# First expert layer with W1's blocks as the stationary operand, and W1 loaded once per slot

## The diff under test

In the product x W1 the operands change places: the stationary operand is now a 128x128 block of W1 and the moving one is turned x, 128 columns, so that the product comes out turned. 24 matmuls of 128 columns replace 6 of 512. The eight transposes of hidden on TensorE and their three copies on VectorE go; ReLU on ScalarE writes straight into `hid_t`. The transposes of the previous slot's output move between the two halves of x W1. W1 is no longer loaded per expert but by SyncE for every slot, whole (1536 KB), into the buffer of the slot's parity, when x W1 of the slot before the previous user is done; slot 1's load starts at the head of the stage. W2 of experts 2 to 7 is loaded in two halves from GpSimd's queue. W1 of expert 1 is no longer loaded during the attention.

```diff
-            for e in range(2):
-                load_expert(sp, io["w1"], io["w2"], e, keep["w1s"], keep["w2s"], keep["s_w"][e], keep["s_w"][e])
+            load_w1(sp, io["w1"], 0, keep["w1s"][:, 0, :, :], keep["s_slot"][0])
+            for e in range(2):
+                sp.dma_start(keep["w2s"][:, e, :, :], io["w2"][e, :, :].rearrange("(m p) n -> p m n", p=P)
+                             ).then_inc(keep["s_w"][e], 16)
...
@@ first_layer, sync
-            for e in range(2, E):
-                done = sp.value_load(last_slot[0:1, e - 2:e - 1], min_val=1, max_val=SLOTS)
-                sp.wait_ge(s_o, done + CREDIT)
...
+            def body(i, q, turn):
+                expert = sp.value_load(slot_expert[0:1, bass.ds(i + 1, 1)], min_val=0, max_val=E - 1)
+                if not (isinstance(i, int) and i == 0):
+                    sp.wait_ge(s_h, 2 * i + CREDIT)
+                load_w1(sp, io["w1"], expert, w1s[:, 1 - q, :, :], s_slot[1 - q])
+            last = loop(sp, body)
...
@@ gpsimd
+            for e in range(2, E):
+                done = pool.value_load(last_slot[0:1, e - 2:e - 1], min_val=1, max_val=SLOTS)
+                pool.wait_ge(s_o, done + CREDIT)
+                pool.sem_inc(s_turn, 1)
+                for k in range(2):
+                    half = slice(k * (KF // 2), (k + 1) * (KF // 2))
+                    pool.dma_start(w2s[:, e % 2, half, :], io["w2"][e, k * (FF // 2):(k + 1) * (FF // 2), :].rearrange(
+                        "(m p) n -> p m n", p=P)).then_inc(s_w2, 16)
+                    pool.wait_ge(s_w2, 32 * (e - 2) + 16 * (k + 1))
+                pool.sem_inc(s_expert, 1)
@@ scalar
-                    act.activation(hid[:, 512 * g:512 * g + 512], p_h[g][:, :], ACT.Relu).then_inc(s_relu, 1)
+                    act.activation(hid_t[:, half * g:half * (g + 1), :], p_h[g][:, :, :], ACT.Relu).then_inc(s_relu, 1)
@@ vector
-                for k in range(NP):
-                    dve.wait_ge(s_ht, NP * i + k + 1 + CREDIT)
...
-                    dve.tensor_copy(hid_t[:, PARTS[k][0]:PARTS[k][-1] + 1, :], p_ht[k][:, :, :]).then_inc(s_htev, 1)
@@ tensor
-                pe.wait_ge(s_expert, expert + 1 + CREDIT)
+                pe.wait_ge(s_slot[q], 16 * (turn + 1))
                 pe.wait_ge(s_xtev, i + 1 + CREDIT)
                 for g in range(2):
+                    if g == 1 and not first:
+                        y_transposes(i - 1, 1 - q)
                     pe.wait_ge(s_relu, 2 * i + CREDIT)
-                    for a in range(KD):
-                        ins = pe.matmul(p_h[g][:, :], x_t[:, q, a, :],
-                                        w1s[:, bass.ds(half, 1), a, 512 * g:512 * g + 512].rearrange("p o f -> p (o f)"),
-                                        start=(a == 0), stop=(a == KD - 1))
+                    for m in range(KF // 2):
+                        for a in range(KD):
+                            f = (KF // 2 * g + m) * P
+                            ins = pe.matmul(p_h[g][:, m, :], w1s[:, q, a, f:f + P], x_t[:, q, a, :],
+                                            start=(a == 0), stop=(a == KD - 1))
                     ins.then_inc(s_h, 1)
                 if not first:
-                    y_transposes(i - 1, 1 - q)
-                pe.wait_ge(s_htev, NP * i + CREDIT)
-                for k, part in enumerate(PARTS):
-                    pe.wait_ge(s_relu, 2 * i + part[-1] // 4 + 1 + CREDIT)
-                    for m in part:
-                        ins = pe.transpose(p_ht[k][:, m - part[0], :], hid[:, m * P:(m + 1) * P], ident[:, :])
-                    ins.then_inc(s_ht, 1)
-                if not first:
                     router(i - 1)
+                pe.wait_ge(s_expert, expert + 1 + CREDIT)
                 pe.wait_ge(s_y, i + CREDIT)
                 for m in range(KF):
-                    for k, part in enumerate(PARTS):
-                        if m == part[0]:
-                            pe.wait_ge(s_htev, NP * i + k + 1 + CREDIT)
+                    if m % (KF // 2) == 0:
+                        pe.wait_ge(s_relu, 2 * i + m // (KF // 2) + 1 + CREDIT)
```

More of the change, by code:

```diff
@@ L36, with load_w1 @@
 TE = CAP // P
-def load_expert(eng, w1, w2, e, w1s, w2s, s_w1, s_w2):
-    eng.dma_start(w1s[:, e % 2, :, :], w1[e, :, :].rearrange("(a p) f -> p a f", p=P)).then_inc(s_w1, 16)
-    eng.dma_start(w2s[:, e % 2, :, :], w2[e, :, :].rearrange("(m p) n -> p m n", p=P)).then_inc(s_w2, 16)
+def load_w1(eng, w1, expert, to, signal):
+    eng.dma_start(to, w1[bass.ds(expert, 1), :, :].rearrange("o (a p) f -> p (o a) f", p=P)).then_inc(signal, 16)
 class Semaphores:
@@ L91, in shared @@
                               ("steps", [P, NT], F32), ("iota_s", [P, SLOTS], F32),
-                              ("slot_expert", [P, SLOTS], I32), ("slot_row", [P, SLOTS + 1], I32),
+                              ("slot_expert", [P, SLOTS + 1], I32), ("slot_row", [P, SLOTS + 1], I32),
                               ("last_slot", [P, E], I32), ("pad_row", [P, E], I32), ("count", [P, E], F32),
@@ L126, in plan_slots @@
     chain(dve.tensor_scalar(which[:, :], which[:, :], float(E - 1), None, ALU.min))
-    chain(dve.tensor_copy(slot_expert[:, :], which[:, :]))
+    chain(dve.tensor_copy(slot_expert[:, 0:SLOTS], which[:, :]))
     chain(dve.tensor_tensor(pick[:, :, :], by_expert(which), by_slot(iota8), ALU.is_equal))
@@ L350, in _ @@
             const(pool.memset(zeros[:, :], 0.0))
-            pool.wait_ge(s_const, 23)
+            const(pool.memset(keep["slot_expert"][:, SLOTS:SLOTS + 1], E - 1))
+            pool.wait_ge(s_const, 24)
             pool.memset(keep["steps"][:, 0:1], -1.0).then_inc(s_const, 1)
@@ L359, in _ @@
             const(pool.tensor_scalar(keep["cand_0"][:, :], keep["cand_n"][:, :], 1.0 / 16, 1.0, ALU.mult, ALU.subtract))
-            pool.wait_ge(s_const, 25)
+            pool.wait_ge(s_const, 26)
             pool.wait_ge(s_shape, 3)
@@ L363, in _ @@
                 const(pool.tensor_copy(keep["fold"][32 * a:32 * a + 32, :], ident[32 * a:32 * a + 32, 32 * a:32 * a + E]))
-            pool.wait_ge(s_const, 28)
+            pool.wait_ge(s_const, 29)
             def decay_r(t):
@@ L402, in _ @@
             act.wait_ge(s_shape, 3)
-            act.wait_ge(s_const, 28)
+            act.wait_ge(s_const, 29)
             act.dma_start(io["y_rows"][NT * P:, :].rearrange("(s p) d -> p s d", p=P),
@@ L647, in _ @@
                     dve.wait_ge(s_shape, 3)
-                    dve.wait_ge(s_const, 28)
+                    dve.wait_ge(s_const, 29)
                 if 0 <= t + 1 < NT:
@@ L1036, in route_any @@
     return {"sync": on_sync, "gpsimd": on_gpsimd, "scalar": on_scalar, "vector": on_vector, "tensor": on_tensor}
-PARTS = range(0, 2), range(2, 4), range(4, KF)
 def first_layer(nc, sb, ps, sem, io, keep):
@@ L1045, in first_layer @@
     logits, tokens = keep["logits"], keep["tokens"]
-    w1s, w2s, s_w = keep["w1s"], keep["w2s"], keep["s_w"]
+    w1s, w2s, s_w, s_slot = keep["w1s"], keep["w2s"], keep["s_w"], keep["s_slot"]
     x_in = sb("x_in", [P, 2, ROW], F32)
     x_t = sb("x_t", [P, 2, KD, P], F32)
-    hid = sb("hid", [P, FF], F32)
     hid_t = sb("hid_t", [P, KF, P], F32)
@@ L1060, in first_layer @@
     p_xt, p_back = p_turn[:, 0:HD].rearrange("p (a n) -> p a n", a=KD), p_turn[:, HD:HD + E]
-    p_h = [ps("p_h0", [P, 512]), ps("p_h1", [P, 512])]
-    p_ht = [ps(f"p_ht{i}", [P, len(part), P]) for i, part in enumerate(PARTS)]
+    p_h = [ps("p_h0", [P, KF // 2, P]), ps("p_h1", [P, KF // 2, P])]
     p_o = ps("p_o", [P, HD])
@@ L1077, in first_layer @@
     s_relu = sem("f_relu")
-    s_ht = sem("f_ht")
-    s_htev = sem("f_htev")
+    s_w2 = sem("f_w2", False)
     s_o = sem("f_o")
@@ L1094, in first_layer @@
     PAIRS = (SLOTS - 1) // 2
-    NP = len(PARTS)
     def loop(eng, body):
@@ L1115, in _ @@
                 sp.sem_inc(signal, CREDIT)
+            def body(i, q, turn):
[4 more added lines that the diff above has]
+            last = loop(sp, body)
+            sp.sem_inc(s_init, 1)
+            for k in range(2):
+                sp.wait_ge(s_slot[k], 16 + 8 * last)
+                sp.sem_inc(s_init, 1)
+        @block.gpsimd
+        def _(pool):
             for e in range(2):
-                sp.wait_ge(s_w[e], 32)
-                sp.sem_inc(s_expert, 1)
+                pool.wait_ge(s_w[e], 16)
+                pool.sem_inc(s_expert, 1)
             for e in range(2, E):
-                done = sp.value_load(last_slot[0:1, e - 2:e - 1], min_val=1, max_val=SLOTS)
-                sp.wait_ge(s_o, done + CREDIT)
[L1124 to L1135, removed]
+                done = pool.value_load(last_slot[0:1, e - 2:e - 1], min_val=1, max_val=SLOTS)
+                pool.wait_ge(s_o, done + CREDIT)
+                pool.sem_inc(s_turn, 1)
+                for k in range(2):
+                    half = slice(k * (KF // 2), (k + 1) * (KF // 2))
```

(17 more changed lines are left out.)

## What the kernel has to compute

```python
def _moe_ref(x, expert_emb, tau, w1, w2):            # after the attention
    logits = normed(x) @ normed(expert_emb).T / tau
    expert_idx = np.argmax(logits, axis=1)
    gate_w = softmax(logits)[np.arange(N), expert_idx]
    for e in range(E):
        mask = expert_idx == e
        h = np.maximum(x[mask] @ w1[e], 0.0)
        out[mask] = gate_w[mask, None] * (h @ w2[e])
    return out

def _moe2_ref(x, w_gate, w1, w2):                    # then the second layer
    # greedy assignment by sorted logits of x @ w_gate, 384 tokens to an expert
    ...
        out[mask] = np.maximum(x[mask] @ w1[e], 0.0) @ w2[e]
```

## The kernel as it stood

| what | value |
|---|---|
| time, median of 3 (lowest to highest) | 903.93 us (901.32 to 905.47) |
| the profiled execution: its own time, its span | 904.15 us, 902.4 us |
| PE busy | 830.1 us (92%) |
| PEld / DVE / ACT / POOL busy | 523.5 / 464.6 / 319.6 / 113.5 us |
| DMA moved | 104.75 MB, mean 116 GB/s |
| first expert layer, first to last x W1 matmul | 204.1 to 542.4 us |

### One profiled run, no edit

One profiled execution on the slowest core, in us unless ns is written; L12 is line 12 of the kernel. 1 busy time (PEld: TensorE's weight loads), 2 busy tenths in 40 slices (PEclk: granted clock), 3 DMA queues, 4 the chain that ended last, 5 costly groups with the idle time before them and its releaser, 6 DMA issues. The chain is left out here.

```text
span 902.4 us, 16489 instructions
## 1 busy us (share of the span) xinstructions
PE 830.1 (92%) x5456; PEld 523.5 (58%) x5457; DVE 464.6 (51%) x1340; ACT 319.6 (35%) x808; POOL 113.5 (13%) x133
## 2 busy tenths in 40 slices
PE   5999999929999999999999995289999999999996
PEld 4888888714555555555555553145565555556663
DVE  7699999643444434443434445746547273652100
ACT  3678778713344334433344331011211111121120
POOL 4124333320000000000000000001020210202101
PEclk9999999968999999999999997579999999999999
DMA  9445655831143324152432110135144150526100
GB/s 299 127 149 185 203 171 181 323 137 28 47 147 105 105 63 129 35 175 70 131 121 80 35 29 15 71 97 175 57 145 149 54 175 18 175 105 217 65 18 28
DMA packets 60352, 104.75 MB, mean 116 GB/s; under 512 B 4473, under 2 KB 42241, under 8 KB 60289
## 3 DMA queue, kind: packets, MB, share of 16 engines
q1 hardware_dynamic: 46272, 76.44, 25.7%
q0 software_dynamic: 4608, 14.31, 4.8%
q10 hardware_dynamic: 9408, 13.18, 4.3%
HBM read 86.02 MB, written 17.89 MB: 115 GB/s over the span
## 5 line engine op out<-in xcount | busy, mean ns | idle before, releaser
L1334 PE MATMUL p_o<-w2s,hid_t 128*128 x432 | 156.8, 497 | 0.0
L1309 PE MATMUL p_h<-w1s,x_t 128*128 x324 | 146.2, 601 | 0.9 <-DVE x_t L1225 0.9
L1771 PE MATMUL p_gh<-g_t,w1s 128*128 128x384 f32 x384 | 136.2, 500 | 0.7 <-ACT g_t L1517 0.7
L1787 PE MATMUL p_go<-w2s,g_hid 128*128 128x384 f32 x384 | 134.1, 492 | 0.0
L1166 ACT ACTIVATE hid<-p_h 128x512 f32<-128x512 f32 x54 | 32.3, 598 | 211.4 <-PE p_h L1309 183.6
L1309 PEld LDWEIGHTS p_h<-w1s,x_t 128*128 128x128 f32 x324 | 62.4, 193 | 74.5 <-issue 73.0
L1334 PEld LDWEIGHTS p_o<-w2s,hid_t 128*128 128x128 f32 x432 | 75.8, 190 | 41.2 <-issue 5.2
L1771 PEld LDWEIGHTS p_gh<-g_t,w1s 128*128 128x128 f32 x384 | 70.2, 191 | 43.3 <-issue 4.4
L1787 PEld LDWEIGHTS p_go<-w2s,g_hid 128*128 128x128 f32 x384 | 69.7, 190 | 40.4
L1491 POOL DMA_INDIRECT g_in<-y_rows,table x24 | 24.1, 1002 | 535.8 <-DVE table L1646 530.9
L1531 ACT ACTIVATE g_hid<-p_gh 128x384 f32<-128x384 f32 x64 | 31.4, 491 | 120.9 <-PE p_gh L1771 120.9
(11 more groups left out here) (259 smaller groups left out, 1163.3 us busy)
## 6 DMA issues: line engine op xcount, KB each, us to landing
kr_t<-in_kr_t SPq DMA_DIRECT2D x24, 512.0 KB, 4.0
w1s<-in_w1b SPq DMA_DIRECT2D x8, 1536.0 KB, 6.4
w2s<-in_w2b SPq DMA_DIRECT2D x8, 1536.0 KB
w1s<-in_w SPq DMA_DIRECT2D x12, 768.0 KB
w2s<-in_w SPq DMA_DIRECT2D x12, 768.0 KB
w_pad<-in_w_t SPq DMA_DIRECT2D x24, 256.0 KB
v_pad<-in_v_pad SPq DMA_DIRECT2D x24, 256.0 KB, 4.1
x_in<-sorted_rows ACTq DMA_DIRECT2D x28, 198.0 KB, 2.5
```

Of the source, the lines that this page charges most:

```text
L1309: ins = pe.matmul(p_h[g][:, :], x_t[:, q, a, :], w1s[:, bass.ds(half, 1), a, 512 * g:512 * g + 512].rearrange("p o f -> p (o f)"), start=( ...
L1334: ins = pe.matmul(p_o[:, :], hid_t[:, m, :], w2s[:, bass.ds(half, 1), m, :].rearrange("p o n -> p (o n)"), start=(m == 0), stop=(m == KF - 1))
L1771: ins = pe.matmul(p_h[n % 3][:, :], w1s[:, p % 2, a, m * P:(m + 1) * P], x_t[:, a, :], start=(a == 0), stop=(a == KD - 1))
L1787: ins = pe.matmul(p_o[n % 2][:, :], hid[:, m, i * P:(i + 1) * P], w2s[:, p % 2, m, :], start=(m == 0), stop=(m == KF - 1))
```

## Expected

The prediction took TensorE's stream to bound the first expert layer: 0.84 us gained a slot over 27 slots, 22.7 us, less 1.5 us at the stage's head, so 903.9 - 22.7 + 1.5, about 882.5 us, range 872 to 897.

## Measured

The kernel now needs 2.5% less time.

The kernel with the change took 881.23 us (median of 4 runs, 879.44 to 882.22), the kernel before 904.23 us in the same comparison (901.32 to 905.47): a ratio of 0.9748, 95% interval 0.972 to 0.9776, so 23.0 us less.

The account below looks back on a forecast made before the run.

Parts of the forecast that it names:

- Only TensorE's stream counts in this stage: First expert layer: TensorE is busy all 60 us from 320 to 380 us, so only changes in its stream count.
- Removing the transposes gives 1.11 us a slot: TensorE's stream per slot: the eight transposes of hidden go, 1.11 us from their start to the router's matmuls.
- the unfavourable case: x W1 at 139 ns a record takes 6.67 us, a slot 0.41 us longer, kernel about 916 us; slower 0.09.
- x W1 grows by 0.27 us, at 113 ns for a record: x W1 per slot: 48 records of 128 columns at 113 ns take 5.42 us against 5.15, a loss of 0.27 us.
- The rival, that load and stream add up: x W1: a weight load doesn't hide fully behind so short a matmul; 139 ns a record, about 916 us; slower 0.09.
- Loading W1 28 times is free: W1 loads per slot: 1.5 MB in about 12 us on DMA engines three quarters idle, no wait in steady running.
- 1 to 2 us lost at the head of the stage: Head of the first expert layer: slot 1's W1 load collides with the first x fetch, costing 1 to 2 us.
- The attention and the second layer don't change: Attention before and second layer after the changed stage: claimed unchanged, with no term in the sum.

## Looking back

### Why the prediction was right

The forecast was 882.5 us and the kernel took 881.2. The main cause is shown: TensorE's stream of a slot became 0.81 us shorter, 12.76 to 11.95 us, because eight transposes of hidden left it and the new form of x W1 costs only 0.30 us more. Over 26 slots that is 21.1 us; the first slot, which runs partly at a lower granted clock, gave another 2.4 us.

1. *Only TensorE's stream counts in this stage.* Right. With the new loads and the old operands the kernel took 902.8 us, ratio 0.9994 (0.9966 to 1.0023) to before, and a slot stayed at 12.76 us. With eight idle transposes put back into the changed kernel, VectorE still free of its three copies, a slot took 12.82 us and the kernel 903.7 us (one run).

2. *Removing the transposes gives 1.11 us a slot.* Too much by 0.09 us, and it is not all transposing. Put back with nothing to wait for, the eight lengthen the slot by 0.87 us. Another 0.15 us was a wait halfway for the second half's ReLU. The last 0.09 us was the step from the last transpose to the router's narrower matmuls, some 200 ns in place of 110; it was not gained but stands behind x W1 now. So 1.02 us went. The same misreading was in the unfavourable case, which took 1.11/8 = 139 ns as the pace of a weight load and its matmul; that number held the wait and the step, and the transposes' own pace was 109 ns.

3. *x W1 grows by 0.27 us, at 113 ns for a record.* It grew by 0.30 us, to 5.45 us, of which 0.09 is the step to the router that the forecast had counted as gained. A record itself takes 112 ns (24 in 2.68 us), and the 48 cost 0.21 us more than the 5.15 us of before. The two errors cancel: -1.02 + 0.21 is -0.81 us, as is -1.11 + 0.30. The reason for the 112 ns is shown too: with only 64 moving columns, half of the streaming, the records behind the first of each half kept 112 ns, and in the attention six full loads with 8 moving columns take 115 ns each, while sixteen pairs with half as many weight columns take 38 ns each. A fresh 128x128 weight block costs some 112 ns, and 128 moving columns at 107 ns (a quarter of the 430 ns of 512) hide just beneath it. The rival, that load and stream add up, would by these figures have made it some 217 ns a record. The Trainium skill, on its page "TensorE: Matmul & The Clock Gate", section "LDWEIGHTS (loading the stationary operand)", puts a load at the number of columns over 1.2 in ns, which for 128 columns gives an estimate of 107 ns. The pace measured here is 5 ns above that.

4. *Loading W1 28 times is free.* Right. DMA in the stage went from 28% to 60% busy, and taking the loads away (25% busy) left the slot at 11.95 us and the kernel at 882.5 us.

5. *1 to 2 us lost at the head of the stage.* Wrong, it was 0. SyncE issued slot 1's load at 198.22 us, when the first x had just landed (PE turned it from 198.28); the wait for it was 14.6 us in both kernels. The two transfers never met.

6. *The attention and the second layer don't change.* Wrong in the profiles, both ways, by terms that the sum did not have. The attention ended 4.2 us earlier, since TensorE still ran slowly until about 31.6 us in the profile of before and only until about 22 us in that of after: the same four transposes, started at 22.05 and 22.00 us, took 1.12 and 0.66 us. (That is read from the lengths; the granted clock of 14 to 30 us reads 1.00 in both.) It looks like a matter of the single execution: in the four others, of variants with either form of x W1, the stage began at 200.1 to 201.7 us. Part of the first slot's 2.4 us looks alike: in the execution without the reloads that slot, with the same matmuls, took 13.25 us against 12.27. The rest of the kernel after the first layer got 2.9 us longer, which is told below.

So the number is partly luck. The sum had 21.2 us to gain (22.7 less 1.5; 903.9 - 22.7 + 1.5 is 882.7, not 882.5), and the medians differ by 23.0. The profiles give 23.5 for the stage, nothing lost at its head, 2.9 given back behind it, and 4.2 from the attention that the change did not earn. Two executions whose attention ended alike (201.05 and 201.09 us), the old operands with the new loads and the new operands without reloads, differ by 17.9 us of span: 22.2 in the stage, 4.3 given back. The sum had nothing for what the second layer takes back, and the differences between executions hid it.

### What to carry to other kernels

When an intermediate must come out turned for the next matmul, swapping the operands of the first one removes the transposes and their copies. Price it by the weight loads that it adds: with float32 blocks of 128x128 and 128 moving columns, load (112 ns) and stream (107 ns) are nearly balanced, and at 64 columns next to nothing more was gained (0.10 us of 5.45 a slot). Before taking a pace from the time of a group in a trace, look for a wait in its middle and for the step to the next group. Pay with DMA traffic where, as here, the engines have room for it (28% busy before, 60% after) and TensorE is seen not to wait for it.

### What was not expected of the hardware

The second layer, whose code is the same, ran slower in the profiles with the new x W1 ahead of it. Two stretches counted from its first x transpose, 20 us and then 50 us (columns PE, PEld, DVE, ACT, POOL, granted clock, DMA share, GB/s). The kernel before:

```profile
590.10:610.10 20.00, 17.99 (x136) 10.08 (x136) 7.59 (x22) 3.44 (x7) 0.00 (x0) 0.79 0.26 86
610.10:660.10 50.00, 48.42 (x328) 28.96 (x327) 31.98 (x83) 8.73 (x18) 6.68 (x7) 1.00 0.43 150
```

The new loads with the old operands:

```profile
586.60:606.60 20.00, 17.99 (x136) 10.08 (x136) 7.57 (x22) 3.43 (x7) 0.00 (x0) 0.79 0.27 89
606.60:656.60 50.00, 48.48 (x328) 29.00 (x327) 32.03 (x83) 8.71 (x18) 6.73 (x7) 1.00 0.43 150
```

The kernel after:

```profile
562.30:582.30 20.00, 17.98 (x131) 9.98 (x132) 6.78 (x18) 2.94 (x6) 0.00 (x0) 0.69 0.27 88
582.30:632.30 50.00, 48.49 (x309) 28.54 (x308) 29.69 (x78) 8.71 (x18) 5.92 (x6) 0.97 0.35 125
```

The changed kernel with eight transposes put back:

```profile
586.10:606.10 20.00, 17.99 (x130) 9.90 (x131) 6.65 (x17) 2.95 (x6) 0.00 (x0) 0.68 0.28 88
606.10:656.10 50.00, 48.51 (x299) 28.36 (x298) 29.59 (x78) 8.73 (x18) 5.92 (x6) 0.97 0.35 124
```

The granted clock comes back later (0.69 against 0.79 in the first stretch) and falls once more (0.97 against 1.00 in the second). From the first to the last x transpose the second layer took 270.4 us before and 270.4 with the new loads alone, but 273.9 us after, 274.7 without the reloads, 274.8 with half of the columns and 274.3 with the transposes put back. So 3.5 to 4.4 us are given back, in all four profiles with the new x W1 and in neither of the two without; each is a single execution. It is not the loads (they run in one of the two without, and are missing in one of the four with) and not the moment at which the layer starts (586 us in one of each kind). Whether and why the form of matmul in the stage before bears on the clock here is open; no run was made for it.
